# A third buffer for queries and keys, and unread products between TensorE's stages, in the opening rounds of an attention and MLP kernel

## What was changed

`qk_sb` gets three places in place of two, and each pair is loaded one step earlier. At the start three pairs of queries and keys are issued ahead of the values, and the second window load moves behind the first weights and the fourth pair. In the rounds, `pe_keep_busy` puts products of the mask with the identity, into a bank that nobody reads then, between TensorE's stages: 8 once in round 0, and 4, 4 and 5 in a round.

```diff
+QK_RING = 3
...
-        qk_sb = sb("qk_sb", [P, 2, 2, SEQ + 2])
+        qk_sb = sb("qk_sb", [P, QK_RING, 2, SEQ + 2])
...
-            ring = i % 2
-            if i >= 2:
-                sp.wait_ge(s_sd, i - 1)
+            ring = i % QK_RING
+            if i >= QK_RING:
+                sp.wait_ge(s_sd, i - QK_RING + 1)
...
-            load_qk(sp, n + 2)
-            if n > 0:
-                load_windows(sp, n + 1)
+            load_qk(sp, n + 3)
+            load_windows(sp, n + 1)
...
             for i in pairs_in(1, g):
-                if i + 2 < NPAIR:
-                    load_qk(sp, i + 2)
+                if i + 3 < NPAIR:
+                    load_qk(sp, i + 3)
...
-            load_qk(sp, 0)
-            load_qk(sp, 1)
+            for i in range(QK_RING):
+                load_qk(sp, i)
             load_groups(sp, 0)
             load_windows(sp, 0)
-            load_windows(sp, 1)
...
+        def pe_keep_busy(n):
+            for _ in range(n):
+                nc.tensor.matmul(mlp_ps[1][:, 0:LOC], ident16[:, :],
+                                 mask[:, 0:TJ, :].rearrange("p j k -> p (j k)"), start=True, stop=True)
+
         def pe_round(pe, n):
             if n == 0:
                 pe_scores_loc(pe, 0)
+                pe_keep_busy(8)
             pe_scores_ds(pe, n)
             if n < PAIRS:
                 pe_scores_loc(pe, n + 1)
             if n > 0:
-                for kt in range(2):
-                    pe_turn_ds(pe, n - 1, kt)
+                pe_turn_ds(pe, n - 1, 0)
+                pe_keep_busy(4)
+                pe_turn_ds(pe, n - 1, 1)
                 pe_values_loc(pe, n - 1)
                 pe_values_ds(pe, n - 1)
             if n < PAIRS:
+                pe_keep_busy(4)
                 pe_turn_loc1(pe, n)
+                pe_keep_busy(5)
                 pe_turn_loc2(pe, n)
```

More of the change, by code:

```diff
@@ L235, in mlp_kernel @@
         s_zero = sem("s_zero")
-        s_qk = [sem(f"s_qk{i}") for i in range(2)]
+        s_qk = [sem(f"s_qk{i}") for i in range(QK_RING)]
         s_vwin = [sem(f"s_vwin{i}") for i in range(2)]
@@ L341, in mlp_kernel @@
         QK_LOAD, WINDOW_LOAD, GROUP_LOAD = 32, 16 * 6, 32
-        ZEROED = 3
+        ZEROED = QK_RING + 1
         def load_qk(sp, i):
-            ring = i % 2
-            if i >= 2:
-                sp.wait_ge(s_sd, i - 1)
+            ring = i % QK_RING
+            if i >= QK_RING:
+                sp.wait_ge(s_sd, i - QK_RING + 1)
             for a, src in enumerate((qT, kT)):
@@ L600, in downsample_qk @@
         def downsample_qk(g, i):
-            ring = i % 2
+            ring = i % QK_RING
             qk = qk_sb[:, ring, :, 0:SEQ].rearrange("p a (s g) -> p a s g", g=FACTOR)
             half = [qk_tmp[:, k, :].rearrange("p (a s) -> p a s", a=2) for k in range(2)]
-            g.wait_ge(s_qk[ring], QK_LOAD * (i // 2 + 1))
+            g.wait_ge(s_qk[ring], QK_LOAD * (i // QK_RING + 1))
             g.wait_ge(s_qkds, 3 * i)
@@ L760, in pe_scores_loc @@
                                  start=True, stop=False)
-            pe.wait_ge(s_qk[ring], QK_LOAD * (i // 2 + 1))
+            pe.wait_ge(s_qk[ring], QK_LOAD * (i // QK_RING + 1))
             for swap in range(2):
@@ L1743, in _ @@
         def _(d):
-            nc.vector.memset(qk_sb[:, 0, :, SEQ:SEQ + 2], 0.0).then_inc(s_zero, 1)
-            nc.vector.memset(qk_sb[:, 1, :, SEQ:SEQ + 2], 0.0).then_inc(s_zero, 1)
+            for i in range(QK_RING):
+                nc.vector.memset(qk_sb[:, i, :, SEQ:SEQ + 2], 0.0).then_inc(s_zero, 1)
             nc.vector.memset(q_ds[:, :, :], 0.0).then_inc(s_zero, 1)
```

## What the kernel has to compute

```python
def _attn_ref(q, k, v):
    ...
    q_d = q.reshape(B, H, Sd, factor, D).mean(axis=3)   # k_d, v_d likewise
    out_d = sm_attn(q_d, k_d, v_d)
    out_up = np.repeat(out_d, factor, axis=2)
    mask = np.abs(pos[:, None] - pos[None, :]) < factor
    scores = scale * np.matmul(q, k.transpose(0, 1, 3, 2))
    scores = np.where(mask, scores, -1000000000.0)
    ...
    out_local = np.matmul(attn, v)
    return (out_up + out_local).astype(np.float32)

x = attention, as 2304 tokens x 512
x = (silu(x @ w_gate) * (x @ w_val)) @ w_out        # d_ff 1536
x = h * h @ w2_out, with h = max(x @ w2_in, 0)      # d_ff 2048
```

## The kernel as it stood

| | |
|---|---|
| time, median of 3 (range) | 943.93 us (942.46 to 945.2) |
| profiled execution: time / span | 945.5 / 943.7 us |
| TensorE (PE) busy | 915.8 us, 97% |
| VectorE (DVE) busy | 649.4 us, 69% |
| ScalarE (ACT) busy | 403.7 us, 43% |
| GpSimd (POOL) busy | 225.8 us, 24% |
| mean granted TensorE clock | 0.982 |

### One profiled run, no edit

One profiled execution on the slowest core, in us unless ns is written; L12 is line 12 of the kernel. 1 busy time (PEld: TensorE's weight loads), 2 busy tenths in 40 slices (PEclk: granted clock), 3 DMA queues, 4 the chain that ended last, 5 costly groups with the idle time before them and its releaser, 6 DMA issues.

```text
span 943.7 us, 17134 instructions
## 1 busy us (share of the span) xinstructions
PE 915.8 (97%) x6704; PEld 881.8 (93%) x6704; DVE 649.4 (69%) x1110; ACT 403.7 (43%) x733; POOL 225.8 (24%) x279
## 2 busy tenths in 40 slices
PE   6889999999999999999999999999999999999998
PEld 4678998998999999989999989999999999999998
DVE  6557555655287847696747598666788666778775
ACT  2445454545246443536443535232435232435231
POOL 5575454544242100231100133000323000302000
PEclk8589999999999999999999999999999999999999
DMA  6553333322231111321031121000232010211422
GB/s 198 174 175 93 104 91 103 105 68 73 81 113 49 53 34 34 96 87 49 30 108 53 60 90 67 1 18 17 82 101 71 17 51 17 79 59 54 135 68 67
DMA packets 70880, 71.36 MB, mean 76 GB/s; under 512 B 27280, under 2 KB 58000, under 8 KB 70800
## 3 DMA queue, kind: packets, MB, share of 16 engines
q1 hardware_dynamic: 68496, 65.55, 22.8%
q10 hardware_dynamic: 2304, 4.72, 1.3%
HBM read 56.10 MB, written 14.16 MB: 74 GB/s over the span
## 4 chain that ended last, share of the span: by engine, by line
PE 80%; DVE 9%; ACT 5%; issue 2%; SPq 1%; POOL 1%; DMA 0%; ACTq 0%; DVEq 0%
PE mlp_ps L929 11%; PE mlp_ps L930 10%; PE mlp_ps L931 10%; PE sc L929 5%; PE sc L930 5%; PE sc L931 5%; PE xp L930 4%; PE xp L929 4%; PE xp L931 4%; PE tr L788 3%; PE sd L929 2%; PE sd L931 2%; PE sd L930 2%; PE sc L769 2%; PE tr L929 2%
## 5 line engine op out<-in xcount | busy, mean ns | idle before, releaser
L1309 ACT ACTIVATE wh_hi<-hbuf 128x384 fp32r<-128x384 f32 x144 | 72.4, 524 | 85.4 <-DVE hbuf L1595 61.0
L689 POOL TENSOR_TENSOR w_raw<-w_raw 128x256 f32<-128x256 f32 x16 | 16.7, 1045 | 355.8 <-DMA w_raw<-w_in 355.8
L1603 DVE TENSOR_TENSOR wh_lo<-hbuf,wh_hi 128x384 fp32r<-128x384 f32 x144 | 76.0, 560 | 24.1 <-ACT wh_hi L1309 20.6
L1558 DVE TENSOR_TENSOR ring<-ring_raw,ring 128x768 fp32r<-128x768 f32 x96 | 90.3, 963 | 0.0
L1258 ACT ACTIVATE ring<-ring_raw 128x768 fp32r<-128x768 f32 x96 | 75.3, 836 | 28.9 <-DVE ring_raw L1552 28.6
L929 PE MATMUL mlp_ps<-ring,w_hi 128*128 128x384 f32 x240 | 80.6, 336 | 2.5 <-DVE vbuf L1571 1.9
L931 PE MATMUL mlp_ps<-ring,w_lo 128*128 128x384 f32 x240 | 80.2, 334 | 0.0
L930 PE MATMUL mlp_ps<-ring,w_hi 128*128 128x384 f32 x240 | 80.2, 334 | 0.0
L929 PE MATMUL mlp_ps<-wh_hi,w_hi 128*128 128x384 f32 x216 | 73.2, 339 | 2.6 <-DVE wh_lo L1603 1.5
L930 PE MATMUL mlp_ps<-wh_lo,w_hi 128*128 128x384 f32 x216 | 72.2, 334 | 0.0
L931 PE MATMUL sc<-wh_hi,w_lo 128*128 128x384 f32 x216 | 72.2, 334 | 0.0
(11 more groups left out here) (201 smaller groups left out, 2715.1 us busy)
## 6 DMA issues: line engine op xcount, KB each, us to landing
ring_raw<-x_whole SPq DMA_DIRECT2D x24, 384.0 KB, 3.6
ring_raw<-y_whole SPq DMA_DIRECT2D x24, 384.0 KB, 3.6
qk_sb<-qT SPq DMA_DIRECT2D x16, 288.0 KB, 2.9
qk_sb<-kT SPq DMA_DIRECT2D x16, 288.0 KB, 3.2
v_grp<-v SPq DMA_DIRECT2D x32, 144.0 KB
x_whole<-x_f ACTq DMA_DIRECT2D x16, 288.0 KB, 2.7
y_whole<-ypart SPq DMA_DIRECT2D x3, 1536.0 KB, 5.7
v_win<-v SPq DMA_DIRECT2D x64, 64.0 KB, 2.6
```

Of the source, the lines that this page charges most:

```text
L689: nc.gpsimd.tensor_tensor(block(5), block(7), block(4), ALU.add).then_inc(s_usum[i], 1)
L1309: nc.scalar.activation(hi[:, f, t, :], hbuf[:, e, :], ACT.Copy).then_inc(s_shhi, 1)
L1558: nc.vector.tensor_tensor(ring[:, SLOTS[g][p], 1, :, :], whole(g, p), ring[:, SLOTS[g][p], 0, :, :].bitcast(F32), ALU.subtract).then_inc(s ...
L1603: nc.vector.tensor_tensor(lo[:, f, t, :], hbuf[:, e, :], hi[:, f, t, :].bitcast(F32), ALU.subtract)\
```

## A guess before measuring

TensorE was taken to bound most of the span, with early attention rounds partly at half clock. Gains of 4 + 3.6 + 1.4 + 1 = 10 us, less 1 us for new waits, led to 935.0 us, range 931.0 to 940.5.

## Timing with the edit

The edit saved 0.9% of the run time.

| | before | changed |
|---|---|---|
| time, median (range) | 943.74 us (942.46 to 945.2, 4 executions) | 935.34 us (934.64 to 936.63, 4) |
| ratio, 95% interval | | 0.991 [0.9893, 0.9927] |
| profiled execution: time / span | 945.5 / 943.7 us | 935.1 / 933.3 us |
| mean granted clock of it | 0.982 | 0.998 |

The kernel is 8.4 us faster by the medians; the two profiled executions lie 10.4 us apart. The forecast was 935.0 us.

The account below looks back on a forecast made before the run.

Parts of the forecast that it names:

- The forecast's 4 us: Start of round 2: about 4 us earlier, as TensorE's 2.85 us key wait and VectorE's 3.82 us turns wait go.
- Forecast 7.8 us: Attention rounds at the start: about 7.8 us each, from 6.9 us at the upper clock level plus fillers.
- 4 + 3.6 + 1.4 + 1: Round 2 starts 4 us earlier; 3.6 off the 11.4 us round, 1.4 off the 9.2 us one, 1 off the last.
- took off 1 us: Allowance of 1 us for new waits, subtracted from the 10 us of gains.
- the net sum of 9 us: Whole kernel: the 10 us of gains in the first rounds less 1 us for new waits.
- a small cost (0.6 to 0.8 us a round): Four fillers before the first local turns cost 0.6 to 0.8 us; the other five and four lie in waits.
- The way to the other side: Clock falls anyway, fillers cost 3.5 us a round, loads return only 4 us: about 948 us; slower given 0.07.

Follow-up runs that it names:

- the third place alone: Against the kernel before: third place for queries and keys, no fillers, second window load back at the start ahead of the first weights; 939.89 us, ratio 0.9956.
- the new order alone: Against the kernel before: only the new order of loads, still two places and no fillers; 939.86 us, ratio 0.9951.
- the fillers that cost time: Against the changed kernel: the 8 fillers of round 0 and the 4 before the local turns taken out, those in waits kept; 935.25 us, ratio 0.9917.
- quicker GpSimd order: Against the changed kernel: in GpSimd's last round, low part of pair 3's x made before the third weight unit's low part; 935.95 us, ratio 0.9920.
- earlier request for value groups: Against the changed kernel: the one value-group buffer refilled after the two half sums that read it, not after the third sum; 936.17 us, ratio 0.9921.
- later weights: Against the changed kernel: weights of the fourth hidden tile and of the outputs loaded and split one to two steps later; 934.83 us, ratio 0.9900.

## Afterwards

### Why the prediction was right

The time was right within 0.4 us (935.0 forecast, 935.34 measured), and so was the larger part of the mechanism; the share given to the fillers was not.

- **The missing keys were the hole, and the clock fell in it.** The forecast was that loading pair 2's keys at the start takes away a wait of 2.85 us, that round 2 begins 4 us earlier, and that the clock then stays at its upper level. Round 2 began 5.1 us earlier: 2.9 us of waiting gone, 2.9 us off the same products at the upper level, less 0.7 us by which the unread products ("fillers") of round 0 delay what follows. The forecast's 4 us counted the waits only. The clock stayed at 1.00 up to 46 us. This is the main cause: with the loads alone, without one filler, the kernel took 936.7 us (ratio 0.9927), four fifths of the changed kernel's gain (0.991). It takes both halves of the new loading: the third place alone took 939.89 us and the new order alone 939.86 us, each with a new hole of 2.5 to 3.5 us behind which the clock fell. With the loads alone TensorE was no busier from 4 to 36 us than in the kernel before (25.14 of 32 us against 25.18) and still at the upper level.
- **Size of the rounds.** Forecast 7.8 us for rounds of 11.4 and 9.2 us; measured 7.48. Forecast gain up to the MLP 4 + 3.6 + 1.4 + 1 = 10 us; measured 12.0 us (first MLP product at 41.34 us, before at 53.36). The terms were each a little small: measured 5.1, 3.9, 1.75 and 1.3 us.
- **New waits.** The forecast took off 1 us for them without naming one. It was 1.5 us: 12.0 us at the first MLP product became 10.5 us ten microseconds later, through a wait of 2.73 us for GpSimd's low part of x and a stretch of about 3.4 us at clock 0.50 behind it.
- **The two medians.** Profile against profile the gain is 10.4 us, median against median 8.4 us. The difference is the kernel before: its executions spread from 939.0 to 946.8 us, and its profiled one, at clock 0.982, was one of the slower. In the 50 executions of it that were timed beside the experiments, those at clock 0.982 had a median of 946.4 us, those at 0.987 one of 943.2 and those at 0.991 one of 940.9. The changed kernel's nine were all at 0.998 and within 2.0 us. A forecast worked from one trace of such a kernel should ask first where that execution lies in the spread. That the time came out within 0.4 us is luck: the net sum of 9 us was 1.4 us short of the profiles' 10.4 us, and the profiles' gain 2.0 us more than the medians'.
- **The step that was off: what the fillers do.** The forecast counted them as a small cost (0.6 to 0.8 us a round) beside a clock that they help to hold. Measured: put alone into the kernel before, they gave nothing (943.9 us, ratio 1.0008). They did bring the clock back there (0.993 to 0.998), but the quicker rounds then waited 6.9 us for keys, against 3.0 us before. Taking them out of the changed kernel made it slower by 1.0 to 1.4 us by the medians (936.7 against 935.7 and 935.34 us, from different groups of executions, intervals overlapping), so their worth is not resolved. Doubled, they cost 4.1 us (939.78 us). What they seem to buy is steadiness: clock 0.998 in all nine executions of the changed kernel and a range of 2.0 us, 0.991 to 0.996 and a range of 3.4 us in six without.
- **Where the rest went.** After the change the 16 DMA engines are full in the rounds (share 1.04 from 4 to 36 us, before 0.65), and no single further change gave a gain that its interval resolves: leaving out the fillers that cost time gave 935.25 us, a quicker GpSimd order 935.95 us, an earlier request for value groups 936.17 us, later weights 934.83 us. In part the time came back as waits of ScalarE for weights (from 12 to 52 us 1.9 us in all in the changed kernel, 5.0 us without the costly fillers, 5.1 us with the quicker GpSimd order, 6.1 us with no filler), which, as ScalarE works in order, hold up TensorE's turned probabilities. Full DMA engines alone do not explain it, since the fastest kernel had a share of 1.00 as well, in its profiled execution. SyncE's issuing is a rival that no run tested: in the changed kernel it fills the chain of work from 18.90 to 31.80 us. Loading the later weights after the rounds, together with the GpSimd order, and without any filler, gave 931.77 us (ratio 0.9875): 3.9 us below the changed kernel beside it, 935.70 us. With 9 fillers a round left in, it was 933.01 us. Every execution of both lay below every one of the changed kernel beside them, though the intervals of the ratios touch.
- **The way to the other side** (clock falls anyway, about 948 us) was not seen in any execution of the changed kernel.

The price of a filler was forecast at 0.15 to 0.2 us at the upper level. The chain of waits with later weights has four at 0.54 us and five at 0.68, which is 0.135 us each. The Trainium skill, in "TensorE: Matmul & The Clock Gate", Part 1, gives the distance of two products as the columns over 2.4 GHz plus about 2.5 ns; for 320 columns that is an estimate of 0.136 us, and the trace agrees.

Not settled: whether the fillers are worth anything at all in the changed kernel. Loads alone and the changed kernel were timed in different groups, and 1 us is within what the medians move. Open too is what drops the clock where no long wait precedes: in the fastest kernel's profiled execution it fell at about 37 us, and in the kernel before a second time at about 49.8 us, with no wait over 1 us since it had come back at 43 us. Also open is which of later weights and GpSimd order gives the larger part of the best kernel's gain; later weights alone gave 934.83 us, the order alone 935.95 us.

### What to carry to other kernels

When a clock falls, look first for the hole in front of it and what released it. Here keys issued too late were the hole; closing it kept the clock up for three rounds without any artificial work, while artificial work without closing it gave nothing. Not every fall has such a hole in front of it.

Before counting on shorter rounds, set the DMA share of the stretch against the new length: 0.65 busy in 11 us is about 0.95 in 7.5 us if the same bytes move, and here the next waits were for loads, some through an engine that works in order and stood in front of something it did not need yet. Then try to move what is not needed soon out of the stretch.

Two binding items at the same length can hide each other: removing either one (costly fillers, or early weights) moved the time by under 1 us, removing both with one small reorder of GpSimd gave 2.7 us, and 3.9 us with the other fillers gone too. That the two hid each other is the likeliest reading; no run made the pair of changes without the reorder.

### What the runs showed of the hardware

- **The clock's level is not told by how busy TensorE is.** In the kernel before it stayed at 0.50 through 11.4 us in which TensorE was busy for 10.21 us. With the loads alone it stayed at 1.00 through 32 us in which TensorE was busy for 25.14 us. In the first case the clock had fallen at about 15.7 us, 1 us into the wait of 2.85 us; in the second no wait after the first products was over 1.4 us. A long wait is not needed either: in the kernel before the clock fell again at about 49.8 us, with waits of at most 0.95 us since it had come back at 43 us.
- **The start of the trace shows a clock that the products do not have.** The first forty local scores, at 4.3 us, take 2.39 us in every kernel, as they do at 0.50 (17.52 us before), against 1.34 us at 1.00; the record says 1.00 there. In the kernel before the first forty that take 1.34 us start at 9.05 us.
- **Landing times grow with the load.** From issue to landing in the first 60 us, queries took a median of 4.4 us in the kernel before and 4.9 us in the changed one, keys 6.0 and 6.9 us, windows of 64 KB 2.7 and 5.1 us. Over the whole span of the kernel before it was 2.9 us for queries and 3.2 us for keys. Issuing is serial as well: the twelve window loads ahead of the first weights in the kernel before took SyncE from 3.46 to 11.45 us. In the first 60 us of the changed kernel 8,880 of 14,457 packets are under 512 B, most of them from the windows. The Trainium skill, in "DMA: Bandwidth & Descriptors", Specifications, puts the smallest transfer for full rate at 512 B; no run here changed the size of the windows' packets.
